# Attention groups 6 and 7 scored from split parts instead of plain float32

**Profiler page.** How to read it: one execution, slowest core, us unless ns; L and a number is a source line. 1 busy time by engine, 2 the same in 40 slices (tenths; PEclk the granted TensorE clock), 3 DMA queues, 4 the chain that set the end, 5 groups by cost and what they waited for, 6 DMA issues and landing times.

```text
span 629.7 us, 10366 instructions
## 1 busy us (share of the span) xinstructions
PE 622.2 (99%) x3706; PEld 585.1 (93%) x3706; DVE 443.7 (70%) x703; ACT 375.9 (60%) x853; POOL 358.2 (57%) x441
## 2 busy tenths in 40 slices
PE   8999999999999999999999999999999999999997
PEld 6889999999999999999999999998999999999996
DVE  5655656354655656443577789989999799998995
ACT  4755765365544545443222577778877777778884
POOL 6999866022333334330222469887777677767774
PEclk9999999999999999999999999999999999999999
DMA  8785211052021402000343210021001100001001
GB/s 256 241 261 219 109 43 43 1 164 84 1 85 44 142 17 70 18 2 0 134 134 117 87 66 2 0 101 52 1 1 57 58 37 0 1 1 52 1 0 56
DMA packets 28972, 43.36 MB, mean 69 GB/s; under 512 B 4081, under 2 KB 19441, under 8 KB 28401
## 3 DMA queue, kind: packets, MB, share of 16 engines
q1 hardware_dynamic: 28912, 42.61, 20.4%
HBM read 36.31 MB, written 6.29 MB: 68 GB/s over the span
## 4 chain that ended last, share of the span: by engine, by line
PE 96%; ACT 1%; issue 1%; DVE 1%; POOL 0%; DMA 0%; DVEq 0%; ACTq 0%; POOLq 0%; SPq 0%
PE h_ps L1551 27%; PE y_ps L1863 21%; PE y_ps L1563 21%; PE s_ps L1551 11%; PE o_ps L1551 5%; PE o_ps L1681 3%; PE s_ps L1608 2%; PE s_ps L1630 2%; PE s_ps L1604 1%; PE o_ps L1691 1%; PE y_ps L1604 1%; PE y_ps L1651 1%; DMA consts<-in_consts 0%; PE y_ps L1630 0%; PE o_ps L1651 0%
## 5 line engine op out<-in xcount | busy, mean ns | idle before, releaser
L1551 PE MATMUL h_ps<-xT,weights 128*128 128x384 f32 x960 | 190.2, 339 | 0.4 <-DVE sq L1246 0.3
L1551 PEld LDWEIGHTS h_ps<-xT,weights 128*128 128x128 f32 x960 | 167.3, 188 | 3.7 <-issue 2.5
L1563 PE MATMUL y_ps<-hid,weights 128*128 128x384 f32 x768 | 149.7, 338 | 0.0
L1863 PE MATMUL y_ps<-weights,hid 128*128 128x512 f32 x576 | 141.9, 392 | 0.0
L1563 PEld LDWEIGHTS y_ps<-hid,weights 128*128 128x128 f32 x768 | 132.8, 188 | 0.5 <-issue 0.5
L1863 PEld LDWEIGHTS y_ps<-weights,hid 128*128 128x128 f32 x576 | 107.1, 188 | 19.4 <-POOL hid L789 0.3
L880 ACT ACTIVATE sq<-sq 128x384 f32<-128x384 f32 x64 | 33.4, 522 | 105.3 <-DVE sq L1246 105.3
L789 POOL TENSOR_TENSOR hid<-p_buf,hid 128x384 fp32r<-128x384 f32 x63 | 64.2, 1019 | 46.8 <-ACT hid L1109 46.8
L1207 DVE TENSOR_TENSOR hid<-sq,hid 128x384 fp32r<-128x384 f32 x64 | 46.5, 726 | 60.1 <-ACT hid L839 60.1
L1236 DVE RECIPROCAL s_ps<-q_buf 128x384 f32<-128x384 f32 x32 | 81.9, 2561 | 3.3
L780 POOL TENSOR_TENSOR q_buf<-h_abs,q_buf 128x384 f32<-128x384 f32 x64 | 65.5, 1024 | 18.2 <-ACT q_buf L856 15.1
(11 more groups left out here) (148 smaller groups left out, 873.5 us busy)
## 6 DMA issues: line engine op xcount, KB each, us to landing
weights_raw<-in_w_pack SPq DMA_DIRECT2D x32, 512.0 KB, 4.3
bk_raw<-in_k_pack SPq DMA_DIRECT2D x24, 256.0 KB, 3.6
q_pair<-in_q_pack SPq DMA_DIRECT2D x21, 256.0 KB, 3.5
bv<-in_v_pack SPq DMA_DIRECT2D x24, 128.0 KB, 2.6
y_scratch<-xT SPq DMA_DIRECT2D x2, 1536.0 KB, 6.0
xT<-y_scratch SPq DMA_DIRECT2D x2, 1536.0 KB, 6.5
out_y<-out_stage SPq DMA_DIRECT2D x3, 768.0 KB, 3.6
inv_cols<-in_q_pack SPq DMA_DIRECT2D x3, 256.0 KB, 3.4
```

The costliest lines, as they stand in the source:

```text
L1551: ins = nc.tensor.matmul(by_tile(bank), weights[:, i, wp, W_IN, t * P:(t + 1) * P], x_part(parity, xp, t), start=(t == 0 and n == 0), stop ...
L1563: ins = nc.tensor.matmul(y_ps[:, m, 0:NT], weights[:, i, wp, W_OUT, m * P:(m + 1) * P], hid[:, i % 2, gp, :], start=(i == 0 and n == 0), s ...
L1863: ins = nc.tensor.matmul(y_bank(turn, t), hid2[:, i % RING, gp, t * P:(t + 1) * P], weights[:, i, wp, W_OUT, :], start=(i == 0 and n == 0) ...
```

**Timings so far.**

| | before |
|---|---|
| time, median of 3 runs | 632.0 us (631.71 to 632.59) |
| profiled execution, its own time | 631.54 us |
| its span | 629.7 us |
| TensorE busy | 622.2 us (99%) |
| VectorE, ScalarE, GpSimd busy | 443.7, 375.9, 358.2 us |
| granted TensorE clock | 1.00 |
| DMA moved | 43.36 MB, mean 69 GB/s |

**Task.**

```python
# batch 2, 8 heads, seq 768, head dim 64 -> x has 1536 rows of 512
scores = scale * (q @ k.T); keep = is_sink | in_window        # others -1e9
a = exp(scores - max); a = a / (sum(a) + 1e-9); x = a @ v
h = maximum(x @ moe_w_in, 0); x = (h * h) @ moe_w_out         # 512 -> 2048 -> 512
h = x @ moe2_w_in
g = (a0 + a1*h + a2*h**2 + a3*h**3) / (1 + |b0|*|h| + |b1|*h**2 + 1e-6)
out = g @ moe2_w_out
```

**Modification.** Groups 6 and 7 (units 24 to 31) are scored like the later groups, from split parts. Their keys and queries are loaded into a stretch of the tensor xT that holds no activations yet. ScalarE makes the high parts of the keys after slots 11 and 14 and of the queries after slots 18 and 22; VectorE makes the low parts in eight pieces after slots 13 to 25. GpSimd splits groups 4 and 5, and not 6 and 7, for their second use as the keys before, and does so between the first weights. The loads are reordered: the keys of group 6 go ahead of those of group 4. The semaphore declarations are cut from the diff.

```diff
--- before.py
+++ after.py
@@ -51,6 +51,7 @@
     U_ALL = H * TILES
     LEAD = 30
     EARLY = 8
+    RAW = 6
     EARLY_W = 8
     N_RING = 3
     P_ALL = U_ALL // 2
@@ -80,6 +81,11 @@
         raw_mem.close()
         weights = sb("weights", [P, FT, 2, 2, DM], F32R)
 
+        early_mem = ExitStack()
+        sb("first_slots", [P, QT, 2, KC, P], F32, early_mem)
+        early_keys = sb("early_keys", [P, 2, GROUP, P], F32, early_mem)
+        early_q = sb("early_q", [P, 2, GROUP * P], F32, early_mem)
+        early_mem.close()
         xT = sb("xT", [P, 2 * QT, 2, KC, P], F32R)
         ident = sb("ident", [P, P], F32)
         consts = sb("consts", [P, 10], I32)
@@ -261,14 +267,24 @@
             i = (k // 2) % KT
             return slice(SINK_CAP + P * (i % 2), SINK_CAP + P * (i % 2) + P)
 
+        def raw_keys(k):
+            if RAW <= k < EARLY:
+                return early_keys[:, k - RAW, :, :]
+            return bk_raw[:, heads_of(k), own_cols(k)]
+
         def queries(k):
+            if RAW <= k < EARLY:
+                return early_q[:, k - RAW, :]
             return inv_cols[:, :] if k % 3 == 2 and k <= EARLY else q_pair[:, q_slot(k), :]
 
         def q_slot(k):
             return k % 3 if k <= EARLY else (k - EARLY - 1) % 2
 
         def wait_queries(eng, k):
-            before = k // 3 if k <= EARLY else 3 + (k - EARLY - 1) // 2
+            if RAW <= k < EARLY:
+                eng.wait_ge(early_q_loaded[k - RAW], 16)
+                return
+            before = k // 3 if k <= EARLY else 2 + (k - EARLY - 1) // 2
             eng.wait_ge(q_loaded[q_slot(k)], 16 * (before + 1))
 
         def heads_of(k):
...
@@ -457,11 +477,17 @@
 
                 if EARLY + 2 <= k:
                     sp.wait_ge(kq_ready, k - EARLY - 1)
-                elif 4 <= k:
+                elif EARLY <= k:
+                    sp.wait_ge(u_scored, GROUP * (k - 3))
+                    sp.wait_ge(bk_low, 2 * (k - EARLY + 1))
+                elif 4 <= k < RAW:
                     sp.wait_ge(u_scored, GROUP * (k - 1))
-                sp.dma_start(bk_raw[:, heads_of(k), own_cols(k)], k_pack[k]).then_inc(k_loaded[k % 4], 16)
+                sp.dma_start(raw_keys(k), k_pack[k]).then_inc(k_loaded[k % 4], 16)
 
             def load_q(k):
+                if RAW <= k < EARLY:
+                    sp.dma_start(queries(k), q_pack[k]).then_inc(early_q_loaded[k - RAW], 16)
+                    return
                 if EARLY + 3 <= k:
                     sp.wait_ge(kq_ready, k - EARLY - 1)
                 elif 3 <= k:
@@ -506,14 +532,30 @@
                 load_v(3)
                 load_weights(0, 1)
                 load_sinks(0)
-                for k in range(4, EARLY + 2):
-                    load_k(k)
-                    load_q(k)
-                    load_weights(0, k - 2)
-                    if k <= EARLY:
-                        load_v(k)
-                load_weights(0, EARLY)
-                load_weights(0, EARLY + 1)
+                load_k(RAW)
+                load_k(4)
+                load_q(4)
+                load_k(RAW + 1)
+                load_q(RAW)
+                load_weights(0, 2)
+                load_v(4)
+                load_k(5)
+                load_q(5)
+                load_q(RAW + 1)
+                load_weights(0, 3)
+                load_v(5)
+                load_weights(0, 4)
+                load_v(6)
+                load_k(EARLY)
+                load_q(EARLY)
+                load_weights(0, 5)
+                load_v(7)
+                load_k(EARLY + 1)
+                load_q(EARLY + 1)
+                load_weights(0, 6)
+                load_v(8)
+                for i in (7, 8, 9):
+                    load_weights(0, i)
 
                 for k in range(EARLY + 2, GROUPS + 1):
                     if k < GROUPS:
@@ -673,12 +715,13 @@
 
                 pool.wait_ge(k_loaded[k % 4], 16 * (k // 4 + 1))
                 wait_queries(pool, k)
+                pool.wait_ge(u_scored, GROUP * (k - 1))
                 r = k % 2
                 pool.tensor_scalar(bq_hi[:, r, :], queries(k), 1.0, 0.0, ALU.mult, ALU.add
-                                   ).then_inc(bq_high, 1)
+                                   ).then_inc(bq_high_pool, 1)
                 split_k(heads_of(k), own_cols(k), bk_low)
                 lows[0] += 1
-                pool.wait_ge(bq_high, k - EARLY + 1)
+                pool.wait_ge(bq_high_pool, k - EARLY + 1)
                 pool.wait_ge(bk_low, lows[0])
                 for n in range(2):
                     at = slice(2 * P * n, 2 * P * (n + 1))
@@ -688,8 +731,8 @@
 
             def split_earlier(k):
 
-                pool.wait_ge(k_loaded[(k - 2) % 4], 16 * ((k - 2) // 4 + 1))
-                for cols in (own_cols(k - 2), slice(0, SINK_CAP)):
+                pool.wait_ge(k_loaded[k % 4], 16 * (k // 4 + 1))
+                for cols in (own_cols(k), slice(0, SINK_CAP)):
                     split_k(heads_of(k), cols, bk_low)
                     lows[0] += 1
                     pool.wait_ge(bk_low, lows[0])
@@ -697,16 +740,21 @@
             splits, lows = [0], [0]
 
             def banded():
-                for i in range(5):
+                def weight(i):
                     weight_high(0, i)
                     weight_low(i, w_high, i + 1)
+
+                weight(0)
                 pool.wait_ge(ks_loaded, 16)
-                for split in (split_earlier, split_kq):
-                    for k in (EARLY, EARLY + 1):
-                        split(k)
-                for i in range(5, EARLY_W):
-                    weight_high(0, i)
-                    weight_low(i, w_high, i + 1)
+                split_earlier(RAW - 2)
+                weight(1)
+                split_earlier(RAW - 1)
+                for i in (2, 3):
+                    weight(i)
+                for k in (EARLY, EARLY + 1):
+                    split_kq(k)
+                for i in range(4, EARLY_W):
+                    weight(i)
                 def halves(p):
 
                     u = 2 * p
@@ -985,6 +1033,16 @@
                     act.wait_ge(kq_ready, k - EARLY)
                     nc.scalar.activation(bkT[:, heads_of(k), own_cols(k)], bk_raw[:, heads_of(k), own_cols(k)],
                                          ACT.Copy)
+                    nc.scalar.activation(bq_hi[:, k % 2, :], queries(k), ACT.Copy).then_inc(bq_high, 1)
+
+                def keys_high(k):
+
+                    act.wait_ge(k_loaded[k % 4], 16 * (k // 4 + 1))
+                    nc.scalar.activation(bkT[:, heads_of(k), own_cols(k)], raw_keys(k), ACT.Copy
+                                         ).then_inc(bk_high_early, 1)
+
+                def queries_high(k):
+                    wait_queries(act, k)
                     nc.scalar.activation(bq_hi[:, k % 2, :], queries(k), ACT.Copy).then_inc(bq_high, 1)
 
                 def step(kind, n):
@@ -1026,6 +1084,10 @@
                     slot(s)
                     for qt in done_at(s):
                         tile_out(qt)
+                    if s in (11, 14):
+                        keys_high(RAW + (11, 14).index(s))
+                    if s in (18, 22):
+                        queries_high(RAW + (18, 22).index(s))
                 step("A", LEAD // 2)
                 square(0, 0)
                 hidden(0, 0)
@@ -1341,6 +1403,19 @@
                     nc.vector.tensor_tensor(bq_lo[:, k % 2, :], queries(k), bq_hi[:, k % 2, :].bitcast(F32),
                                             ALU.subtract).then_inc(kq_ready, 1)
 
+                def keys_low(k, n):
+                    dve.wait_ge(bk_high_early, k - RAW + 1)
+                    two = slice(heads_of(k).start + 2 * n, heads_of(k).start + 2 * n + 2)
+                    nc.vector.tensor_tensor(bkT[D:P, two, own_cols(k)], raw_keys(k)[D:P, 2 * n:2 * n + 2, :],
+                                            bkT[D:P, two, own_cols(k)].bitcast(F32), ALU.subtract
+                                            ).then_inc(kq_early, 1)
+
+                def queries_low(k, n):
+                    dve.wait_ge(bq_high, k - RAW + 1)
+                    at = slice(2 * P * n, 2 * P * (n + 1))
+                    nc.vector.tensor_tensor(bq_lo[:, k % 2, at], queries(k)[:, at], bq_hi[:, k % 2, at].bitcast(F32),
+                                            ALU.subtract).then_inc(kq_early, 1)
+
                 def step(kind, n):
                     if kind == "A" and n < P_ALL:
                         scores(2 * n)
@@ -1374,6 +1449,10 @@
                     slot(s)
                     for qt in done_at(s):
                         tile_out(qt)
+                    if s in (13, 15, 16, 17):
+                        keys_low(*divmod((13, 15, 16, 17).index(s) + 2 * RAW, 2))
+                    if s in (19, 21, 23, 25):
+                        queries_low(*divmod((19, 21, 23, 25).index(s) + 2 * RAW, 2))
                 step("A", LEAD // 2)
                 relu(0, 0)
```

(11 more changed lines are left out.)

**Effect.** New time over old: 1.0061, so slower.

| | before | after |
|---|---|---|
| time, median of 8 runs each | 632.16 us (631.60 to 632.59) | 635.37 us (634.72 to 638.39) |
| ratio to before, 95% interval | | 1.0061 (1.0043 to 1.0080) |
| profiled execution, its own time | 631.54 us | 635.31 us |
| its span | 629.7 us | 633.4 us |
| first matmul of the first layer starts | 38.66 us | 41.48 us |

The ratio is worked out from all the runs; the medians alone are 3.2 us, or 0.5%, apart, and two of the eight runs after took over 638 us. The traced time is lost in the lead: 2.8 of the 3.1 us by which TensorE's last stretch is late are there at 41.5 us. The last 0.6 us of the difference between the spans lie behind TensorE's work, in the final store.

The account below looks back on a forecast made before the run. TensorE was taken to bound the lead from about 19 us, VectorE and ScalarE between 14 and 19 us; 632.0 - 1.5 (cheaper scores) + 1.2 (first copy's delay) gave about 631.7 us, range 630.1 to 633.1.

Parts of the forecast that it names:

- TensorE is never idle in the chain after 19 us, so its time saved goes into the total: Attention lead: eight units scored at 0.25 instead of 0.48 us save about 1.9 us, booked at 1.5.
- The first copy waits for its keys and delays the chain: After slot 11: keys land about 17.5 us, ScalarE stands from 16.4, then copies 0.6; delay 1 to 1.5, booked 1.2 us.
- the eight VectorE pieces of 0.35 us fit into the slack of TensorE-bound slots: Lead: eight half-size subtractions, some 0.35 us each by the 0.69 of a whole one; the later ones fit into slack.
- GpSimd's new order has room: Next keys are split by about 41 us and needed at 47.14; the first layer's weights keep their lead.
- The forecast of the strongest gain: First keys land before 16.5 us, ScalarE's copy slips into idle time; 1.9 us less a few tenths stays: 630.4 us.

Follow-up runs that it names:

- the first experiments: Changed kernel with the keys' copy moved (633.97 us), their load issued earlier (634.52), VectorE's four key pieces left out (635.21), or copy moved and pieces out (633.26).

**Why the prediction was wrong.**

The main cause of the loss is ScalarE's copy of the first early keys, put right ahead of work that the first tile's finish waited for: the engine stood 0.92 us for a transfer and copied for 0.63. With this copy alone moved one slot back the kernel took 633.97 us where the changed one took 635.37. That is 1.4 us by the medians and 1.0 when each is counted from the kernel before beside it, of 3.2 us in all. There was next to nothing to pay for it with: the cheaper scores alone, in the kernel before, gave 632.08 us against 632.13.

- **Step: TensorE is never idle in the chain after 19 us, so its time saved goes into the total, 1.9 us, booked at 1.5.** This step failed, and by most. The single costs were right (0.31 us for a unit that took 0.52, 0.50 for the last two that took 0.92). But a full engine was read as nearly the only limit: the prediction took off 0.4 us for ScalarE, and it didn't expect the chain to go through VectorE and ScalarE at the end of a later tile, as it does at the first. Before the change, ScalarE ended the copy that the product after the lead waits for at 37.10 + 0.37 = 37.47 us, TensorE ended its scores at 37.52, and the product began at 37.57 (three pieces of the chain, then a line of ScalarE's timeline):

```profile
36.60 0.92 PE s_ps L1604 x4
37.52 0.05 issue
37.57 1.09 PE o_ps L1681 x16
...
37.10 0.37 ACT L887 ACTIVATE bpT<-y_ps 128x256 f32<-128x256 f32 x1
```

  In each of the eight traces this product began 0.10 us after the end of that copy, in the kernel before too, so ScalarE had no slack there at all. With the scores cheaper and nothing else changed, the chain from 32.15 to 35.51 us was VectorE's and ScalarE's, TensorE waited 0.65 us at the end, and the lead ended 0.46 us earlier. The whole time moved by -0.05 us, with an interval from -0.9 to +0.3.
- **Step: the first copy waits for its keys and delays the chain, 1.2 us.** The mechanism and about the size held: the keys landed at about 17.3 us (17.5 predicted), the tile's high part started 1.47 us late, and moving the copy gave 1.0 to 1.4 us. With the keys' load issued ahead of a weight tile and the sinks, and the copy left in place, the kernel took 634.52 us; in its trace unit 15 was 0.92 us earlier, which is the standing without the copying.
- **Step: the eight VectorE pieces of 0.35 us fit into the slack of TensorE-bound slots.** This failed too, in price and in slack. The 0.35 was half of a 128x512 subtraction, but VectorE's instructions of 256 columns took 0.42 us in the kernel before as well. And the pieces read both inputs from SBUF: the four for keys took 0.98, 0.89, 0.64 and 0.42 us, and all eight 5.0 us together against the 2.8 of the prediction. The first stood between two units' masks while the chain was VectorE's: unit 16 is another 1.0 us late behind it. With the copy moved, leaving the four key pieces out as well gave another 0.7 us (633.26 against 633.97 us). The four for queries were not left out alone; with the copy moved, one of them took 0.98 us and the next unit was another 0.74 us late.

  The Trainium skill, "SBUF — State Buffer", section "Who interferes with whom", says that a VectorE instruction with two SBUF inputs contends with a GpSimd instruction that reads SBUF. The trace agrees: the 0.98 us piece began at 20.05 us, while GpSimd's two subtractions of 19.34 to 20.75 ran, and VectorE's instructions with a PSUM input kept 0.69 and 0.42 us in both kernels. The traces show more: the long pieces end when GpSimd lets go. The first ended at 21.03 us, 0.28 us after GpSimd's 20.75, the second at 23.10, 0.27 us after the end at 22.83 of GpSimd's copy begun at 21.78. In the traces of the six kernels that have such pieces, all 24 that took over 0.45 us ended 0.27 or 0.28 us after the end of a GpSimd instruction that had begun before them. It was not tried with GpSimd kept silent.
- **Step: GpSimd's new order has room.** It held: the ninth group's parts were made by 42.0 us, and used at 50.20.
- **The account.** By the medians 1.4 us for the copy's place, 0.7 for the key pieces, and 1.5 that were left with both taken out (633.26 against 631.76 us). These add up to 3.6 and not 3.2 us, because the kernel before had 632.16 us beside the changed one and 631.76 beside the others; counted each from its own, the copy's place is worth 1.0. Of the 1.8 us by which the trace of the kernel without both is longer, 0.9 are in the lead, where ScalarE stood 0.62 us for the late keys once more, ahead of a copy of turned probabilities that TensorE waited for. Another 0.7 lie behind the last matmul, about as much as in the changed kernel's trace (0.6). What made the end longer stays open, and so does whether it belongs to the change: there is one trace of each kernel.
- **The forecast of the strongest gain**, that the first keys land before 16.5 us and 630.4 us follow, was worth less than it said as well: with the keys landed early the kernel took 634.52 us, since the copy itself, the pieces and the missing gain stayed.

**What to carry to other kernels.**

A chain that runs through one engine shows who came last, not by how much. Before booking a saving on it, find when the next engine's result was ready at the point where they meet (here the copy was done 0.10 us before the product began, which is no slack at all), and ask what that result hangs on. Here it hung partly on TensorE and partly on VectorE and ScalarE, and of 1.9 us 0.46 came through in the lead's trace. A wait for a transfer put into an engine's queue holds all that stands behind it, so extra work that depends on a load goes behind the urgent work of its slot and is given a margin on the landing: these keys landed between 17.3 and 18.1 us in the traces with the same order of loads. Price an added VectorE instruction by a row with its own width and its own kind of inputs, and ask what GpSimd is doing at that time.

**What the runs showed of the hardware.**

- A VectorE subtraction of 64x256 with both inputs in SBUF took 0.42 us at its shortest and 0.98 at its longest, in one execution, with GpSimd at work beside it. Its subtractions that read PSUM did not vary: the three of 128x512 up to 42 us took 0.69 us each, in both kernels. GpSimd was slower in turn: four of its subtractions for the weights, beside such pieces, took 3.27 us together, and 2.79 in the kernel before.
- Short idle of TensorE may cost more than itself. In the one trace where the granted clock fell within the lead, with the plain float32 scores put back into the changed kernel, TensorE had been busy 0.10, 0.68, 0.87 and 0.64 us in the four microseconds from 18 to 22, and from 22.7 to about 26 us it ran at half its clock, 1.2 and not 2.4 GHz. From the start of unit 16 to that of unit 18 it took 3.91 us there and 2.25 in the changed kernel's trace, where TensorE had been busy 0.60, 0.66, 0.93 and 0.26 us in the same four microseconds and the clock stayed at 1.00. The Trainium skill, "TensorE: Matmul & The Clock Gate", section "What's actually happening", says that the clock is set by how busy the engine has been lately; the fall behind the idle time fits this, and why the changed kernel's trace, with nearly as much of it, had none stays open.
- This may go with the spread. Of the 8 runs of the changed kernel two took 638.39 and 638.25 us, with a mean clock of 0.994, and the others 634.72 to 636.01 with 0.997 to 1.000. The 20 runs of the kernel before beside the first experiments lay between 631.45 and 632.78 us. These two long runs have no trace, so that their clock fell at the same place is likely and not shown. The changed kernel's profiled run had 0.998, and there the clock was low only behind the last TensorE work, which costs nothing.
